# Seven-product up-projections over pairs of token tiles, with the two MLPs run one after the other

## The diff under test

The tokens are taken as 6 pairs of tiles (the first pair 2 x 448 columns, the others 2 x 512) and the hidden blocks as 8 pairs. One step s is one pair of hidden blocks for one pair of tiles. The up-projection of a step is a 2 x 2 product of blocks: weights A (hidden block by channel half) times tokens B (channel half by tile). It is made from seven block products (Winograd's variant of Strassen) in place of eight: A11 B11, A12 B21, S1 T1, S2 T2, S4 B22, S3 T3 and A22 T4, each three matmuls. The sums S of the weights are made by GpSimd, those of the tokens (T) by VectorE once for each pair of tiles. Four PSUM banks hold the products; ScalarE copies partial sums out of a bank to SBUF ("snap") before TensorE accumulates on in it, and VectorE adds ("add") the copies to other banks. The down-projection of step s-1 (4 times 6 matmuls) is interleaved with the products of step s. The hidden blocks (1,2) and (2,2) are activated and split together, 1024 columns in one instruction.

All 6 pairs go through MLP 1 first (48 steps), its result is stored to a DRAM buffer `mid`, and then through MLP 2 (48 steps), which loads it from there. One set of split weights lies in SBUF at a time; that of MLP 2 is loaded and split during the last pair of MLP 1. There are no hardware loops any more. The warming matmuls ahead of the work are 40 instead of 20.

The diff, cut to its core; of the removed lines, which stand in the kernel before, only those of the constants are told here: `LAG`, `H_BANKS` and the slot counts are gone, and `WARM` was 20.

```diff
+    H = J // 2
+    PAIRS = -(-S // (2 * BANK))
+    N0 = (S - (PAIRS - 1) * 2 * BANK) // 2
+    R = 2 * PAIRS
+    HALF = PAIRS * H
+    STEPS = 2 * HALF
     SLOPE = 0.01
+    WARM = 40
     DMA = 16
...
+        x_hi = [sb(f"x_hi{i}", [P, 7, BANK], f32r) for i in range(2)]
+        x_lo = [sb(f"x_lo{i}", [P, 7, BANK], f32r) for i in range(2)]
+        c = sb("c", [P, 3, BANK])
+        e = sb("e", [P, 4, BANK])
...
+            def load_mid(r):
+                sp.wait_ge(x_ready, GROUPS * r)
+                sp.wait_ge(stored, 2 * DMA * (r - PAIRS + 1))
+                n = width(r)
+                sp.dma_start(x_in[:, :].rearrange("p (k c) -> p k c", k=K)[:, :, 0:2 * n],
+                             mid_h[:, :, pair_tokens(r)]).then_inc(mid_loaded, DMA)
...
+            def store(r):
+                to = mid_h if r < PAIRS else out_h
+                n = width(r)
+                for t in (1, 0):
+                    for k in range(K):
+                        sp.wait_ge(y_copied[t][k], r + 1)
+                    sp.dma_start(to[:, :, tokens(r, t)], result[:, t, :, 0:n]).then_inc(stored, DMA)
...
+            def w_sums(i):
+                a21, a11, a12, a22 = (w_in_raw[:, n, :] for n in range(4))
+                s1, s2, s3, s4 = (w_in_raw[:, n, :] for n in range(4, 8))
+                po.wait_ge(w_in_loaded, 2 * DMA * (i + 1))
+                nc.gpsimd.tensor_tensor(s1, a21, a22, ALU.add).then_inc(w_sum_ready, 1)
+                nc.gpsimd.tensor_tensor(s3, a11, a21, ALU.subtract).then_inc(w_sum_ready, 1)
+                po.wait_ge(w_sum_ready, 4 * i + 1)
+                nc.gpsimd.tensor_tensor(s2, s1, a11, ALU.subtract).then_inc(w_sum_ready, 1)
+                po.wait_ge(w_sum_ready, 4 * i + 3)
+                nc.gpsimd.tensor_tensor(s4, a12, s2, ALU.subtract).then_inc(w_sum_ready, 1)
+            nc.gpsimd.memset(warm[:, :], 0.0).then_inc(warm_ready, 1)
+            for i in range(2 * H):
+                w_sums(i)
...
+            def snap1(s):
+                sc.wait_ge(m1_done, s + 1)
+                free_c(s, leaky11, elu11)
+                nc.scalar.copy(c[:, 0, cols(s)], a_ps[s % 2][:, cols(s)]).then_inc(snap1_ready, 1)
...
+            def step(s):
+                if s > 0:
+                    from_hidden21(s - 1)
+                snap1(s)
+                if 0 < s <= HALF:
+                    split21(s - 1)
+                elif s > HALF:
+                    split_w(s - 1)
+                    one_minus21(s - 1)
+                if s >= HALF:
+                    from_hidden11(s)
+                snap5(s)
+                snap2(s)
+                if s > HALF:
+                    split21(s - 1)
+                split11(s)
+                extra(s)
+                if s < HALF:
+                    split_w(s)
+                else:
+                    from_hidden_w(s)
+                if s % H == 0 and s > 0:
+                    r = s // H - 1
+                    copy_sums(r, 1, 0)
+                    copy_sums(r, 1, 1)
+                    copy_sums(r, 0, 0)
             tanh(0, 0)
...
+            def add11(s):
+                ve.wait_ge(snap1_ready, s + 1)
+                ve.wait_ge(m2_done, s + 1)
+                nc.vector.tensor_tensor(c[:, 0, cols(s)], c[:, 0, cols(s)], b_ps[:, cols(s)], ALU.add).then_inc(c11_ready, 1)
...
+            def add22(s):
+                ve.wait_ge(snap5_ready, s + 1)
+                ve.wait_ge(m7_done, s + 1)
+                nc.vector.tensor_tensor(c[:, 2, cols(s)], c[:, 2, cols(s)], a_ps[s % 2][:, cols(s)], ALU.add).then_inc(c22_ready, 1)
...
+            def leaky_both(s):
+                h, g = c[:, 1:3, cols(s)], e[:, 1:3, cols(s)]
+                ve.wait_ge(c12_ready, s + 1)
+                ve.wait_ge(c22_ready, s + 1)
+                ve.wait_ge(g_w_ready, s)
+                nc.vector.scalar_tensor_tensor(out=g, in0=h, scalar=SLOPE, in1=h, op0=ALU.mult, op1=ALU.max).then_inc(leaky_w, 1)
...
+            def extra(s):
+                r, p = divmod(s, H)
+                if r == 0 and p + 1 < H:
+                    split_w_in(p + 1)
+                    split_w_out(p + 1)
+                if r == PAIRS - 1 and p >= 2:
+                    split_w_in(H + p - 2)
+                    split_w_out(H + p - 2)
+                if r == PAIRS and p in (0, 1):
+                    split_w_in(2 * H - 2 + p)
+                    split_w_out(2 * H - 2 + p)
+                if r + 1 < PAIRS:
+                    if p == 0:
+                        forget(r + 1, 0)
+                    if p == 1:
+                        scan_input(r + 1, 0)
+                        forget(r + 1, 1)
+                    if p == 2:
+                        scan_input(r + 1, 1)
+                        scan(r + 1, 0, 0)
+                    if p == 3:
+                        scan(r + 1, 1, 0)
+                        scan(r + 1, 0, 1)
+                    if p == 4:
+                        scan(r + 1, 1, 1)
+                        save_carry(r + 1)
+                        t_sums(r + 1, 0)
+                    if p == 5:
+                        t_sums(r + 1, 1)
+                        t_sums(r + 1, 2)
+                        split_x(r + 1, 1)
+                    if p == 6:
+                        t_sums(r + 1, 3)
+                        split_x(r + 1, 2)
+                        split_x(r + 1, 3)
+                    if p == 7:
+                        split_x(r + 1, 4)
+                elif r + 1 < R:
...
+            def step(s):
+                before = s - 1
+                if before >= HALF:
+                    act_w(before)
+                elif before >= 0:
+                    leaky_21(before)
+                add11(s)
+                if before >= 0:
+                    split_w(before)
+                if before >= HALF:
+                    act21(before)
+                if s >= HALF:
+                    expm1_11(s)
+                    act11(s)
+                else:
+                    leaky_11(s)
+                if before >= 0:
+                    split21(before)
+                if s < HALF:
+                    split11(s)
+                add12(s)
+                add22(s)
+                if s < HALF:
+                    leaky_both(s)
+                else:
+                    split11(s)
+                extra(s)
+                if s >= HALF:
+                    expm1_w(s)
+                if s % H == 0 and s > 0:
+                    copy_sums(s // H - 1)
...
+            def product(s, a, b, bank, start):
+                r, p = divmod(s, H)
+                n = width(r)
+                if p == 0:
+                    pe.wait_ge(x_ready, GROUPS * r + GROUP[b])
+                out = bank[:, 0:n]
+                at = slice(a * P, (a + 1) * P)
+                hi, lo = x_hi[r % 2][:, b, 0:n], x_lo[r % 2][:, b, 0:n]
+                nc.tensor.matmul(out, w_in_hi[:, p, at], hi, start=start, stop=False, skip_group_check=not start)
+                nc.tensor.matmul(out, w_in_hi[:, p, at], lo, start=False, stop=False, skip_group_check=not start)
+                return nc.tensor.matmul(out, w_in_lo[:, p, at], hi, start=False, stop=True, skip_group_check=not start)
+            def down(s, i, j, t):
+                r, p = divmod(s, H)
+                n = width(r)
+                if p == 0 and j == 0 and r > 0:
+                    for k in range(K):
+                        pe.wait_ge(y_copied[t][k], r)
+                if i == 0 and r % PAIRS == 0:
+                    pe.wait_ge(w_out_ready, H * (r // PAIRS) + p + 1)
+                hi, lo = g_hi[:, i, 0:n], g_lo[:, i, 0:n]
                 for k in range(K):
...
+            def step(s):
+                r, p = divmod(s, H)
+                a = a_ps[s % 2]
+                if r % PAIRS == 0:
+                    pe.wait_ge(w_in_ready, H * (r // PAIRS) + p + 1)
+                if s >= 2:
+                    if s - 2 < HALF:
+                        pe.wait_ge(pre21, s - 1)
+                    else:
+                        pe.wait_ge(elu21, s - 1 - HALF)
+                product(s, A11, B11, a, True).then_inc(m1_done, 1)
+                if s > 0:
+                    pe.wait_ge(c11_ready, s)
+                product(s, A12, B21, b_ps, True).then_inc(m2_done, 1)
+                if s > 0:
+                    down11(s - 1)
+                    pe.wait_ge(c12_ready, s)
+                product(s, S1, T1, c_ps, True).then_inc(m5_done, 1)
+                pe.wait_ge(snap1_ready, s + 1)
+                product(s, S2, T2, a, False).then_inc(m6_done, 1)
+                if s > 0:
+                    down12(s - 1)
+                pe.wait_ge(snap5_ready, s + 1)
+                product(s, S4, B22, c_ps, False).then_inc(m3_done, 1)
+                pe.wait_ge(snap2_ready, s + 1)
+                product(s, S3, T3, a, False).then_inc(m7_done, 1)
+                if s > 0:
+                    down22(s - 1)
+                    down21(s - 1)
+                pe.wait_ge(c22_ready, s + 1)
```

(187 more changed lines are left out.)

536 lines of the change are left out of this document (260 added, 276 removed).

## The program it belongs to

```python
# attention part: x, f_logit (1, 6080, 256), lower_bound (256)
sig = 1.0 / (1.0 + np.exp(-f_logit))
f = lower_bound + (1.0 - lower_bound) * sig
i = 1.0 - f
for t in range(S):
    h = f[:, t] * h + i[:, t] * x[:, t]
    y[:, t] = h
# MLP 1: w_in (256, 2048), w_out (2048, 256)
h = y @ w_in
g = np.maximum(0.01 * h, h)
x1 = g @ w_out
# MLP 2: weights of the same shapes
h = x1 @ w_in2
g = np.where(h > 0.0, h, 1.0 * (np.exp(np.minimum(h, 0.0)) - 1.0))
out = (g @ w_out2).astype(np.float32)
```

## Where the time went without the edit

| what | value |
|---|---|
| median of 3 runs | 1076.26 us (1076.24 to 1077.63) |
| span of the profiled execution | 1075.6 us |
| TensorE (PE) matmuls | busy 1068.0 us, 99%, 4628 instructions |
| TensorE weight loads (PEld) | busy 871.2 us, 81%, beside the matmuls |
| VectorE (DVE) | busy 681.1 us, 63% |
| ScalarE (ACT) | busy 482.4 us, 45% |
| GpSimd (POOL) | busy 0.7 us |
| DMA, HBM read and written | 20.84 MB and 6.23 MB |
| mean granted TensorE clock | 0.998 of full |

### Its profile

How to read it: one execution, slowest core, us unless ns; L and a number is a source line. 1 busy time by engine, 2 the same in 40 slices (tenths; PEclk the granted TensorE clock), 3 DMA queues, 4 the chain that set the end, 5 groups by cost and what they waited for, 6 DMA issues and landing times.

```text
span 1075.6 us, 14083 instructions
## 1 busy us (share of the span) xinstructions
PE 1068.0 (99%) x4628; PEld 871.2 (81%) x4628; DVE 681.1 (63%) x1137; ACT 482.4 (45%) x885; POOL 0.7 (0%) x5
## 2 busy tenths in 40 slices
PE   8999999999999999999999999999999999999998
PEld 6988988888888888888888888888888888888887
DVE  7877745754764675575486477467547646745665
ACT  6665444444444444444444344344444444444343
POOL 0000000000000000000000000000000000000000
PEclk9999999999999999999999999999999999999999
DMA  6430100100000010010010001001001000000000
GB/s 200 125 93 10 40 18 1 39 20 1 18 21 20 0 39 20 0 39 20 0 35 13 10 0 39 20 0 39 20 0 39 20 0 0 0 20 1 1 20 20
DMA packets 19399, 27.36 MB, mean 25 GB/s; under 512 B 1968, under 2 KB 10928, under 8 KB 19376
## 3 DMA queue, kind: packets, MB, share of 16 engines
q1 hardware_dynamic: 19376, 27.07, 7.7%
HBM read 20.84 MB, written 6.23 MB: 25 GB/s over the span
## 4 chain that ended last, share of the span: by engine, by line
PE 99%; DMA 0%; DVE 0%; SPq 0%; ACT 0%; issue 0%
PE h_ps L526 17%; PE h_ps L527 16%; PE h_ps L528 16%; PE y_ps L551 16%; PE y_ps L549 16%; PE y_ps L550 16%; DMA f_in<-f_logitT 0%; DVE scanned L380 0%; DVE x_in L361 0%; ACT f_in L230 0%; ACT result L256 0%; DVE xs_lo L388 0%; DVE f_in L350 0%; SPq L182 0%; SPq L181 0%
## 5 line engine op out<-in xcount | busy, mean ns | idle before, releaser
L266 ACT ACTIVATE pre<-h_ps 128x512 f32<-128x512 f32 (+1 forms) x384 | 228.0, 594 | 580.5 <-PE h_ps L528 580.5
L551 PE MATMUL y_ps<-g_hi,w_lo 128*128 128x512 f32 (+1 forms) x768 | 301.2, 392 | 0.0
L549 PE MATMUL y_ps<-g_hi,w_hi 128*128 128x512 f32 (+1 forms) x768 | 301.2, 392 | 0.0
L550 PE MATMUL y_ps<-g_lo,w_hi 128*128 128x512 f32 (+1 forms) x768 | 301.1, 392 | 0.0
L419 DVE SCALAR_TENSOR_TENSOR act<-pre 128x512 f32<-128x512 f32 (+1 forms) x192 | 131.8, 686 | 234.1 <-ACT pre L266 234.0
L433 DVE TENSOR_TENSOR g_lo<-act,g_hi 128x512 fp32r<-128x512 f32 (+1 forms) x384 | 260.4, 678 | 0.1
L277 ACT CAST g_hi<-act 128x512 fp32r<-128x512 f32 (+1 forms) x384 | 233.3, 608 | 0.7 <-DVE act L426 0.7
L423 DVE TENSOR_SCALAR pre<-pre 128x512 f32<-128x512 f32 (+1 forms) x192 | 81.1, 422 | 144.1 <-ACT pre L266 144.1
L551 PEld LDWEIGHTS y_ps<-g_hi,w_lo 128*128 128x128 f32 x768 | 144.7, 188 | 32.1
L549 PEld LDWEIGHTS y_ps<-g_hi,w_hi 128*128 128x128 f32 x768 | 144.6, 188 | 32.1
L550 PEld LDWEIGHTS y_ps<-g_lo,w_hi 128*128 128x128 f32 x768 | 144.6, 188 | 32.0
(11 more groups left out here) (36 smaller groups left out, 448.1 us busy)
## 6 DMA issues: line engine op xcount, KB each, us to landing
f_in<-f_logitT SPq DMA_DIRECT2D x11, 512.0 KB, 4.0
x_in<-xT SPq DMA_DIRECT2D x11, 512.0 KB, 4.8
outT<-result SPq DMA_DIRECT2D x22, 256.0 KB, 2.0
w_raw<-w_in SPq DMA_DIRECT2D x32, 128.0 KB, 2.2
w_raw<-w_out SPq DMA_DIRECT2D x32, 128.0 KB, 2.3
f_in<-f_logitT SPq DMA_DIRECT2D x2, 224.0 KB, 3.4
x_in<-xT SPq DMA_DIRECT2D x2, 224.0 KB, 3.9
outT<-result SPq DMA_DIRECT2D x2, 224.0 KB, 2.0
```

The costliest lines, as they stand in the source:

```text
L266: nc.scalar.activation(pre[:, j % E_SLOTS, cols], h_ps[j % H_BANKS][:, cols], (ACT.Copy, ACT.Exp)[m]).then_inc(pre_ready, 1)
L549: nc.tensor.matmul(out, w_hi[m][:, j, at], hi, start=(j == 0), stop=False)
L550: nc.tensor.matmul(out, w_hi[m][:, j, at], lo, start=False, stop=False)
L551: last = nc.tensor.matmul(out, w_lo[m][:, j, at], hi, start=False, stop=(j == J - 1))
```

## A guess before measuring

TensorE was taken to bound the kernel: 985 us of matmuls, 25 us of old overhead and 31 us given back made 1041 us; the forecast was 1038 us, range 1016 to 1068.

## On the chip

Change in run time: -2.8%.

The changed kernel takes 1046.83 us (median; 1045.02 to 1047.73) against 1076.25 us (1075.81 to 1077.63) of the kernel before on the same chip: ratio 0.972, 95% interval 0.971 to 0.973. That is 29.4 us less. The profiled execution spans 1045.5 us.

A forecast was written before the change was run, and what follows sets the result against it.

The forecast's parts named there:

- The saving: Whole kernel: 45 matmuls instead of 48 per pair of blocks and tiles, about 1050 us down to 985, 65 us less.
- the old overhead: Whole kernel: 25 us carried over from the kernel before and added to the 985 us of matmuls.
- The start: Before the first matmul: waiting for two tiles' scans, weight sums and wider splits costs an estimated 6 us more.
- The first pair of tiles: First pair: VectorE also splits weights and prepares the next pair, 10.5 us a step against TensorE's 9.1; 12 us more.
- The later losses: After the first pair: last pair of MLP 1 perhaps 3 us, sums' copies 5, tail 5.
- the last pair of MLP 1: Last pair of tiles in MLP 1: loses perhaps 3 us.
- the sums' copies: At the 11 changes of pair: copies of the sums cost 5 us.
- the tail: End of the kernel: the last activation chain is longer and costs 5 us.
- The second bound: Steady steps: VectorE nearly binds; the wide blocks' low part is ready some 0.3 us before TensorE wants it.
- the feared step of 11.2 us: Rival, steps: hand-overs don't fit, VectorE's in-order queue sets 11.2 us instead of 10.4, about 1095 us; chance of slower 0.08.
- The double-width operations: VectorE's work: one double-width operation is a little cheaper than two single ones, 684 ns for a single two-input one.

## Review

### Why the prediction was right, and where its sum was off

**The main cause, shown.** The kernel was bound by TensorE and is so still, outside the first pair of token tiles, and the change takes one block product in eight out of the up-projections: 4320 matmuls of real work instead of 4608, worth 66 us at the measured 232.4 ns from one to the next. Putting three matmuls back into every step (one product made twice) took the time from 1046.8 to 1104.7 us, 57.9 us more, and the steps of 10.46 and 10.50 us in which TensorE never waits grew by 0.70 us, three matmuls. 37 us of the 66 are given back elsewhere, most of it at the start and in the first pair of tiles.

**The saving (forecast 65 us, measured 66).** Right. The forecast took 230.4 ns a matmul from 217 in a 50 us window; a count with both edges in it is one or two too many, and the measured distance is 232.4 ns. That made the work 9 us too short in both kernels, and the old overhead, taken as the rest (25 us), 9 too long, so it fell out of the sum: two errors that cancel. The Trainium skill's page "TensorE: Matmul & The Clock Gate" (Back-to-back issue gap) gives 216 ns for an isolated matmul of 512 columns at full clock and 131 ns as the sustained distance of weight load and matmul pairs; neither is this trace's 232.4, and the measurement decides.

**The start (forecast 6 us more, measured 8.3).** Right in kind. The first product starts at 19.1 instead of 10.8 us: it waits for the scans of two tiles, which run until 15.1 us, for the weight sums on GpSimd until 15.4, and then for the splits of the weights and the tokens. With the sums left out of GpSimd the first product came at 16.9 us and the kernel took 1043.6 us, so they are worth 2.2 of the 8.3 us; that the rest is the wider work itself is read from the timeline and was not tested apart.

**The first pair of tiles (forecast 12 us, measured 19): the term that was mis-sized.** The forecast had VectorE's queue set 10.5 us a step against TensorE's 9.1. The 9.1 was wrong; with the right 9.8 the same working gives 8 x 0.7, about 6 us, so the 12 stands nearer the measured 19 than its reasoning did. VectorE did set steps 2 to 7, at about 11.1 us: with its splits of the weights cut to two columns they took 9.9 us each and the kernel 1039.7 us, 7.1 less. What the forecast left out are the first two steps, which lose 8.8 and 2.8 us. In step 0 there is no older step whose down-projection could fill TensorE's time, and each product waits in turn for a sum of token blocks, its split, or a copy out of PSUM: 3.5 us from the first product to the third, 2.9 from there to the fourth. The first product of step 1 then waits 1.5 us for VectorE's split of the next weights. 34 more warming matmuls, with full clock until 26 us, changed neither these distances nor the time (1046.7 us). Ahead of step 1's products, ScalarE stood behind a transfer for the next pair; moved one step later, the loss went to the next step (12.6 and 10.7 us became 11.1 and 11.9) and the total stayed (1046.5 us).

**The later losses (forecast 3 for the last pair of MLP 1, 5 for the sums' copies, 5 for the tail; measured 9.5 in all).** The sum is close, the terms are not. The last pair of MLP 1 loses 0.2 us. The four pairs between it and the first lose 2.5, nearly all in their second steps: there TensorE waits for ScalarE's copies of the sums, 0.8 us at the worst, when ScalarE itself had stood behind a transfer:

```profile
291.20 1.55 ACT L372 COPY result<-y_ps 128x512 f32<-128x512 f32 x3
...
292.85 0.47 PE L729 MATMUL y_ps<-g_hi,w_out_hi 128*128 128x512 f32 x1 [0.66 <-issue]
```

The matmul that starts the next sum comes 0.10 us after the last of the three copies; the profile names no releaser here, but the kernel has the matmul wait for that copy. The first pair of MLP 2 loses 2.4 us, 1.3 of them at 558.6 us in one wait for the wide low part. In the other pairs of MLP 2 the copies cost nothing; its steps of 10.50 us, with 233.3 ns from matmul to matmul, make up the 1.4. The end costs 3.0 us and shows the longer chain that was forecast (timeline of the changed kernel):

```profile
1034.55 1.04 ACT L359 CAST g_hi<-e 128x1024 fp32r<-128x1024 f32 x1
...
1035.62 1.23 DVE L579 TENSOR_TENSOR g_lo<-e,g_hi 128x1024 fp32r<-128x1024 f32 x1 [1.17 <-ACT g_hi L359]
...
1036.90 0.50 PE L729 MATMUL y_ps<-g_hi,w_out_hi 128*128 128x512 f32 x1 [1.48 <-DVE g_lo L579]
```

**The second bound (forecast: about 0.3 us of room in a step; measured: 0.65 in MLP 1, 0.46 in MLP 2).** Right that TensorE stays the bound, and the feared step of 11.2 us stayed away outside the first pair, where VectorE did set 11.1. The room is read as the time from the end of the wide low part on VectorE to the matmul that uses it, less the 0.05 us which that hand-over takes where TensorE waits for it. In MLP 1:

```profile
388.62 1.22 DVE L579 TENSOR_TENSOR g_lo<-e,g_hi 128x1024 fp32r<-128x1024 f32 x1
...
390.54 0.39 PE L729 MATMUL y_ps<-g_hi,w_out_hi 128*128 128x512 f32 x1
```

388.62 + 1.22 = 389.84, and the matmul starts 0.70 us later. In MLP 2:

```profile
700.32 1.23 DVE L579 TENSOR_TENSOR g_lo<-e,g_hi 128x1024 fp32r<-128x1024 f32 x1
...
702.05 0.40 PE L729 MATMUL y_ps<-g_hi,w_out_hi 128*128 128x512 f32 x1
```

Most full steps of each MLP have the same room, the second step of a pair in MLP 1 none. The double-width operations are cheaper than two single ones (1225 against 2 x 684 ns for the same subtraction), as the forecast said:

```profile
L579 DVE TENSOR_TENSOR g_lo<-e,g_hi 128x1024 fp32r<-128x1024 f32 x36 | 44.1, 1225 | 3.9
...
L575 DVE TENSOR_TENSOR g_lo<-e,g_hi 128x512 fp32r<-128x512 f32 x37 | 25.3, 684 | 0.0
```

That this room is what holds the gain was shown by filling it: 1.37 us more of VectorE work in 80 steps took the kernel to 1085.4 us, with VectorE still idle 9% of the time. 53 of these steps grew. The rest hardly did or not at all, all of the last pair's among them: there VectorE had waited earlier in the step, and the added work went into that wait, so the room at the hand-over alone forecast 65 us where 38.6 came.

The sum had been 1041 and the forecast 1038, three below the sum for no reason that stood in it. Measured is 1046.8: of the difference to the sum, 7 us are the first pair and 2 the start, with 3.5 back from the later terms. That the result lies within 9 us of the forecast owes something to these terms erring to different sides.

### What to carry to other kernels

Where TensorE is busy without a gap, fewer matmuls are worth their number times the measured distance (0.70 us for three here, step by step; 57.9 of 66 us over the whole kernel), as long as the engines that pay for it (here VectorE, from 63% to 84%) keep every hand-over inside the new, shorter step; read that room from the trace as the time between the producer's end and the consumer's start, not from busy shares, and look also for waits of the producer earlier in the same step, which take up added work first. Look for the give-back in the first and last units of work: one unit is larger now (two tiles instead of one), nothing older fills its gaps, and one-time preparation falls into the same steps. Take the distance between matmuls from their starts over many of them, not from a count in a short window.

### What the runs showed of the hardware that was not expected

GpSimd and VectorE slow each other. A 128x128 subtraction or addition on GpSimd takes 0.46 us alone and 0.8 to 1.4 us, once 1.9, when it comes behind or between VectorE operations with two inputs in SBUF, and VectorE's 128x480 activation took 810 ns on the average beside them and 652 ns without them. The Trainium skill's page "SBUF — State Buffer" (Who interferes with whom) says that a VectorE instruction with two SBUF inputs contends with a GpSimd instruction that reads SBUF, and calls such contention an exclusive lock. The trace agrees: below, the GpSimd operation that starts during VectorE's subtraction (until 39.62 us) ends 0.30 us after it, and the VectorE operation that starts before GpSimd's end takes 0.90 us. What this cost the kernel beyond the later start is not cleanly known (with the sums left out, steps 2 to 7 of the first pair took 0.8 us less in sum, but step 1 took 1.3 more).

```profile
20.64 0.46 POOL L248 TENSOR_TENSOR w_in_raw<-w_in_raw 128x128 f32<-128x128 f32 x1
...
38.34 1.28 DVE L579 TENSOR_TENSOR g_lo<-e,g_hi 128x960 fp32r<-128x960 f32 x1
...
38.67 1.25 POOL L252 TENSOR_TENSOR w_in_raw<-w_in_raw 128x128 f32<-128x128 f32 x1
...
39.53 0.90 DVE L553 SCALAR_TENSOR_TENSOR e<-c 128x480 f32<-128x480 f32 x1
```

The granted clock fell to half after the warming matmuls had ended at 12 us (at 16.0 us, until 29.7) and again from 33.1 to 36.5 us, behind the waits at the end of step 0; matmuls of 480 columns then stand 400 ns apart instead of 218. With waits around them this was free for the first 6 us of step 0, which a look at the clock alone would not have told; what the later stretches cost stays open.
